# The second feed-forward layer of an attention and two-layer kernel: eight block products against seven products of block sums

### What does this kernel compute?

```python
# q, k, v: (4, 8, 576, 64) fp32; after attention x has 2304 tokens of 512 values
x = attention(q, k, v)                     # (2304, 512): pooled attention plus a local band
h = x @ moe_w_in                           # (2304, 512) @ (512, 2048)
x = (h / (1 + exp(-h))) @ moe_w_out        # (2304, 2048) @ (2048, 512)
h = x @ moe2_w_in                          # the second layer, same shapes
r = maximum(h, 0)
out = (s * (r * r) + b) @ moe2_w_out
```

### What does the change do?

The second layer's upward product is cut in 2 x 2 blocks by d_model, by pairs of d_ff blocks and by halves of a tile of 768 tokens; the downward one by pairs of d_ff blocks, by two blocks of 128 tokens and by halves of the 512 outputs. Each group of eight block products becomes seven products (Strassen's scheme in Winograd's form) of blocks or of fp32 sums of blocks: sums of tokens' blocks and of weights' blocks before, sums of the products after. Each factor, sums too, is split in high and low and multiplied in three passes as before. Upward there are 24 steps (3 tiles by 8 pairs), each of 7 x 2 x 3 matmuls with 384 moving columns; all of them come first, and the activated result (18.9 MB) goes to DRAM. Then come 9 downward tiles of 256 tokens, each of 4 groups; a group loads 0.5 MB from DRAM and is 2 x 7 x 3 matmuls with 256 moving columns. The stationary operand is a weight block upward and a block of activations downward; before, it was the same. The first layer is as before, but for the places of its weights in SBUF and for what the other engines do beside its last tile: the sums and splits of the second layer's weights and tokens.

```diff
+TP = 768
+TH = TP // 2
+NU = NT // TP
+PAIRS = NF // 2
+STEPS = NU * PAIRS
...
+LEFT = {1: 0, 2: 1, 4: 2, 5: 3, 6: 4, 7: 5, 3: 6}
+RIGHT = {1: 0, 2: 1, 3: 2, 5: 3, 6: 4, 7: 5, 4: 6}
+
+
+XORDER = [5, 1, 2, 3, 6, 7, 4]
+XSLOTS = 8
+X_LOW_VE, X_LOW_GP = [0, 1, 3, 5], [2, 4, 6]
...
+DORDER = [1, 2, 6, 5, 3, 7, 4]
...
+                def load_group(g):
+                    m, j = divmod(g, NG)
+                    n = m * TD // TP * PAIRS + (j + 1) * GROUP
+                    sp.wait_ge(even_stored, 16 * n)
+                    sp.wait_ge(odd_stored, 16 * n)
+                    if g >= 2:
+                        sp.wait_ge(g2_summed, 4 * (g - 1))
+                        sp.wait_ge(g2_raw_low, 2 * (g - 1))
+                    else:
+                        sp.wait_ge(x2_low_ve, len(X_LOW_VE) * NU)
+                        sp.wait_ge(x2_low_gp, len(X_LOW_GP) * NU)
+                    sp.dma_start(g_in[:, g % 2].rearrange("p i h n -> p (i h) n"),
+                                 g2_v[:, 2 * GROUP * j:2 * GROUP * (j + 1), m * TD:(m + 1) * TD]).then_inc(g2_loaded[g % 2], 16)
...
                         if t == N1 - 1 and b == len(BLOCKS) - 1:
 
-                            pe.wait_ge(l.g_ready, s + 2)
-                            up2(0, 0, True, T2)
+                            pe.wait_ge(l.g_ready, s + 1)
+                            for r in (5, 1, 2):
+                                up2(0, r)
...
-                def up2(t, f, first, T):
-                    l = L[1]
-                    if first:
-                        pe.wait_ge(win_ready, NF + f + 1)
-                    pe.wait_ge(l.t_ready, t * NF + f + 1)
-                    for c in range(C):
-                        if f == 0:
-                            pe.wait_ge(x2_ready, C * t + c + 1)
-                        for n, (wp, xp) in enumerate(PASSES):
-                            last = pe.matmul(pH[:, f % 2, 0:T], w_in[:, wp, c, f * P:(f + 1) * P],
-                                             x2_hl[:, xp, c, 0:T], start=c + n == 0, stop=c == C - 1 and n == 2)
-                    last.then_inc(l.h_ready, 1)
...
-                def down2(t, f, first, nj):
-                    l = L[1]
-                    if first:
-                        pe.wait_ge(wout_ready, NF + f + 1)
-                    pe.wait_ge(l.g_split, t * NF + f + 1)
-                    for j in range(nj):
-                        if f == 0 and first:
-                            pe.wait_ge(L[0].y_evac, C * N1 + j + 1)
-                        if f == 0:
-                            pe.wait_ge(l.y_evac, NJ2 * t + j + 1)
-                        for n, (gp, wp) in enumerate(PASSES):
-                            last = pe.matmul(pY[:, j, :], g_hl[:, f % RING, gp, j * P:(j + 1) * P],
-                                             w_out[:, wp, f, :], start=f + n == 0, stop=f == NF - 1 and n == 2)
-                        if f == NF - 1:
-                            last.then_inc(l.y_ready, 1)
...
+                def up2(n, r):
+                    t, i = step(n)
+                    k = XORDER.index(r)
...
+                    if r == 3:
+                        pe.wait_ge(p5_copied, n + 1)
+                    if r == 6:
+                        pe.wait_ge(p1_copied, n + 1)
+                    if r == 7:
+                        pe.wait_ge(c12_made, n + 1)
+                    if r == 4:
+                        pe.wait_ge(c22_made, n + 1)
+                    bank = b_bank(n) if r == 2 else c_bank(n) if r in (5, 3) else a_bank(n)
+                    for c in range(CH):
+                        for q, (wp, xp) in enumerate(PASSES):
+                            last = pe.matmul(bank, wc[i][:, LEFT[r], wp, c * P:(c + 1) * P], xs[:, x_slot(t, k), xp, c, :],
+                                             start=r in (1, 2, 5) and c + q == 0, stop=c == CH - 1 and q == 2,
+                                             skip_group_check=True)
+                    last.then_inc((p1_done, p2_done, p3_done, p4_done, p5_done, p6_done, p7_done)[r - 1], 1)
...
+                def down2(m, i, r):
+                    g = NG * m + i // GROUP
+                    k = DORDER.index(r)
+                    if k == 0 and i % GROUP == 0:
+                        pe.wait_ge(g2_raw_low, 2 * g + 2)
+                        pe.wait_ge(g2_sum_low_gp, g + 1)
+                        pe.wait_ge(g2_sum_low_ve, g + 1)
+                    if k == 0 and m == 0:
...
+                    for q, (gp, wp) in enumerate(PASSES):
+                        last = pe.matmul(acc(m, r), gs[g % GSLOTS][:, LEFT[r], gp, i % GROUP, :], wc[i][:, RIGHT[r], wp, :],
+                                         start=i + q + k % 2 == 0, stop=i == PAIRS - 1 and q == 2, skip_group_check=True)
+                    if i == PAIRS - 1:
+                        last.then_inc(acc_done, 1)
+                    elif k == SEVEN - 1 and i % GROUP == GROUP - 1:
+                        last.then_inc(group_used, 1)
 
                 tile1(N1 - 1, 1, None)
-                pe.wait_ge(L[0].g_ready, N1 * NF + 2)
-                tile2(0, first=True)
-                with pe.Fori(1, N2) as t:
-                    tile2(t)
-                tile2(N2, T=T2_LAST)
+                for r in (3, 6):
+                    up2(0, r)
+                for n in range(1, STEPS):
+                    for r in (5, 1):
+                        up2(n, r)
+                    up2(n - 1, 7)
+                    for r in (2, 3):
+                        up2(n, r)
+                    up2(n - 1, 4)
+                    up2(n, 6)
+                for r in DORDER[:3]:
+                    down2(0, 0, r)
+                up2(STEPS - 1, 7)
+                for r in DORDER[3:6]:
+                    down2(0, 0, r)
+                up2(STEPS - 1, 4)
+                for r in DORDER[6:]:
+                    down2(0, 0, r)
+                for m in range(ND):
+                    for i in range(PAIRS):
+                        for r in DORDER if m + i else []:
+                            down2(m, i, r)
 
 
             @block.scalar
...
+                def g_raw_high(g):
+                    slot, raw = gs[g % GSLOTS], g_in[:, g % 2]
+                    sc.wait_ge(g2_loaded[g % 2], 16 * (g // 2 + 1))
...
+                    copy(slot[:, 0:2, 0].rearrange("p s i k -> p i s k"), raw[:, :, :, 0:P]).then_inc(g2_raw_high, 1)
+                    copy(slot[:, 2, 0], raw[:, :, 1, P:TD]).then_inc(g2_raw_high, 1)
+
+                def g_sum_high(g):
+                    slot = g % GSLOTS
+                    sc.wait_ge(g2_summed, 4 * g + 4)
+                    copy(gs[slot][:, 3:SEVEN, 0], gs_f[slot][:, 3:SEVEN, 1]).then_inc(g2_sum_high, 1)
...
+                def make_c11(n):
+                    ve.wait_ge(p2_done, n + 1)
+                    ve.wait_ge(p1_copied, n + 1)
+                    if n >= E_RING:
+                        ve.wait_ge(even_stored, even_ring(n))
+                    ve.tensor_tensor(even(n)[:, 0:TH], b_bank(n), p1_kept[:], ALU.add).then_inc(c11_made, 1)
+
+                def make_c12(n):
+                    ve.wait_ge(p6_done, n + 1)
+                    ve.wait_ge(p53_copied, n + 1)
+                    ve.tensor_tensor(even(n)[:, TH:TP], a_bank(n), p53_kept[:], ALU.add).then_inc(c12_made, 1)
+
+                def make_c22(n):
+                    ve.wait_ge(p7_done, n + 1)
+                    ve.wait_ge(p5_copied, n + 1)
+                    if n >= O_RING:
+                        ve.wait_ge(odd_stored, odd_ring(n))
+                    ve.tensor_tensor(odd(n)[:, TH:TP], a_bank(n), p5_kept[:, n % 2], ALU.add).then_inc(c22_made, 1)
+
+                def scale_even(n):
+                    ve.wait_ge(even_squared, n + 1)
+                    ve.tensor_scalar(even(n), even(n), sb_col[:, 0:1], sb_col[:, 1:2], ALU.mult, ALU.add).then_inc(even_ready, 1)
...
+                def g_sums(g):
+                    slot, raw = gs_f[g % GSLOTS], g_in[:, g % 2]
+                    ve.wait_ge(g2_loaded[g % 2], 16 * (g // 2 + 1))
...
+                    a11, a12, a21, a22 = raw[:, :, 0, 0:P], raw[:, :, 1, 0:P], raw[:, :, 0, P:TD], raw[:, :, 1, P:TD]
+                    s1, s2, s3, s4 = (slot[:, m, 1] for m in range(3, SEVEN))
+                    ve.tensor_tensor(s1, a21, a22, ALU.add).then_inc(g2_summed, 1)
+                    ve.tensor_tensor(s3, a11, a21, ALU.subtract).then_inc(g2_summed, 1)
+                    ve.wait_ge(g2_summed, 4 * g + 1)
+                    ve.tensor_tensor(s2, s1, a11, ALU.subtract).then_inc(g2_summed, 1)
+                    ve.wait_ge(g2_summed, 4 * g + 3)
+                    ve.tensor_tensor(s4, a12, s2, ALU.subtract).then_inc(g2_summed, 1)
+
+                def g_low_sums(g):
+                    slot = g % GSLOTS
+                    ve.wait_ge(g2_sum_high, g + 1)
+                    split_lo(ve, gs[slot][:, 5:SEVEN, 1], gs_f[slot][:, 5:SEVEN, 1], gs[slot][:, 5:SEVEN, 0], g2_sum_low_ve)
+
+                def make_y(m):
+
```

(109 more changed lines are left out.)

641 lines of the change are left out of this document (479 added, 162 removed).

### Where does the old version spend its time?

The page is one execution under the profiler, slowest core; times in us unless marked ns, Lnnn a source line. Parts: engine busy times, 40 slices in busy tenths (PEclk is TensorE's granted clock), DMA queues, the critical chain, the costliest instruction groups (busy, mean ns, idle before and its releaser), DMA issues.

```text
span 920.1 us, 15572 instructions
## 1 busy us (share of the span) xinstructions
PE 913.7 (99%) x5937; PEld 842.1 (92%) x5937; DVE 428.5 (47%) x909; ACT 372.1 (40%) x1003; POOL 457.2 (50%) x444
## 2 busy tenths in 40 slices
PE   9999999999999999999999999999999999999998
PEld 8999999999999999999999988888888888888897
DVE  6678438557475474564646542242224223222232
ACT  6765444544545435344256532242224223322332
POOL 7888368778597696775742132222222222222122
PEclk9999999999999999999999999999999999999999
DMA  7764462543422524223045320020002000200100
GB/s 198 198 186 134 107 156 49 130 113 83 118 73 75 125 60 120 80 64 81 1 145 166 117 84 1 1 92 0 1 1 91 0 0 0 68 0 0 46 2 23
DMA packets 87121, 68.73 MB, mean 75 GB/s; under 512 B 38672, under 2 KB 72976, under 8 KB 87056
## 3 DMA queue, kind: packets, MB, share of 16 engines
q1 hardware_dynamic: 86896, 67.71, 26.9%
q10 hardware_dynamic: 160, 0.15, 0.1%
HBM read 52.76 MB, written 15.08 MB: 74 GB/s over the span
## 4 chain that ended last, share of the span: by engine, by line
PE 95%; DVE 2%; DMA 1%; SPq 1%; ACT 1%; issue 0%; POOL 0%; POOLq 0%; DVEq 0%
PE pH L953 21%; PE pY L968 21%; PE pY L883 21%; PE pH L878 20%; PE pS L694 3%; PE pS L697 1%; PE pO L764 1%; PE pH L845 1%; PE pO L720 1%; DMA stage_in<-w_in 1%; DVE w_in_hl L345 1%; PE pO L794 1%; SPq L469 0%; PE pY L906 0%; DMA g_gap<-qk 0%; PE pY L735 0%
## 5 line engine op out<-in xcount | busy, mean ns | idle before, releaser
L345 POOL TENSOR_TENSOR g_hl<-act,g_hl 128x288 fp32r<-128x288 f32 (+2 forms) x208 | 198.9, 956 | 431.7 <-ACT g_hl L994 431.7
L883 PE MATMUL pY<-g_hl,w_out_hl 128*128 128x288 f32 x1536 | 234.8, 298 | 0.0
L878 PE MATMUL pH<-x_hl,w_in_hl 128*128 128x288 f32 x1428 | 213.2, 296 | 0.0
L883 PEld LDWEIGHTS pY<-g_hl,w_out_hl 128*128 128x128 f32 x1536 | 211.3, 188 | 1.3 <-POOL g_hl L345 0.2
L953 PE MATMUL pH<-x_hl,w_in_hl 128*128 128x512 f32 (+1 forms) x960 | 208.6, 368 | 0.0
L968 PE MATMUL pY<-w_out_hl,g_hl 128*128 128x512 f32 x864 | 207.8, 390 | 0.0
L953 PEld LDWEIGHTS pH<-x_hl,w_in_hl 128*128 128x128 f32 x960 | 168.9, 188 | 31.0
L878 PEld LDWEIGHTS pH<-x_hl,w_in_hl 128*128 128x128 f32 x1428 | 196.3, 188 | 0.2 <-DVE act L1347 0.2
L968 PEld LDWEIGHTS pY<-w_out_hl,g_hl 128*128 128x128 f32 x864 | 161.2, 188 | 33.1 <-POOL g_hl L345 0.3
L994 ACT ACTIVATE g_hl<-act 128x288 fp32r<-128x288 f32 (+2 forms) x208 | 103.8, 500 | 201.7 <-DVE act L1584 104.0
L1582 DVE TENSOR_TENSOR act<-act 128x512 f32<-128x512 f32 (+1 forms) x80 | 55.5, 694 | 270.9 <-ACT act L1251 270.9
(11 more groups left out here) (158 smaller groups left out, 750.8 us busy)
## 6 DMA issues: line engine op xcount, KB each, us to landing
vd_f<-vp SPq DMA_DIRECT2D x64, 144.0 KB
qk_f<-qk SPq DMA_DIRECT2D x31, 292.0 KB, 3.6
stage_in<-w_in SPq DMA_DIRECT2D x32, 256.0 KB, 2.9
stage_out<-w_out SPq DMA_DIRECT2D x32, 256.0 KB, 3.1
v_loc<-vp SPq DMA_DIRECT2D x24, 240.0 KB, 4.8
score_bands<-act SPq DMA_DIRECT2D x42, 114.8 KB, 2.5
x_scratch<-y_sb SPq DMA_DIRECT2D x8, 576.0 KB, 3.7
out<-o_sb SPq DMA_DIRECT2D x18, 256.0 KB, 2.1
```

The costliest lines, as they stand in the source:

```text
L345: eng.tensor_tensor(lo, full, hi.bitcast(F32), ALU.subtract).then_inc(signal, 1)
L878: last = pe.matmul(pH[:, f % 2, 0:T1], w_in[:, wp, c, f * P:(f + 1) * P], x1[:, par, mp, c, :], start=c + n == 0, stop=c == C - 1 and n == 2)
L883: last = pe.matmul(pY[:, c, 0:T1], w_out[:, wp, f, c * P:(c + 1) * P], g_hl[:, f % RING, mp, 0:T1], start=f + n == 0, stop=f == NF - 1 and ...
```

### What were the times without the change?

| | |
|---|---|
| time, median of 3 runs | 920.73 us (920.43 to 920.89) |
| span of the profiled execution | 920.1 us |
| TensorE (PE) busy | 913.7 us, 99% |
| weight loads (PEld) busy | 842.1 us, 92% |
| VectorE (DVE) busy | 428.5 us, 47% |
| ScalarE (ACT) busy | 372.1 us, 40% |
| GpSimd (POOL) busy | 457.2 us, 50% |
| matmuls of up2, L953, x960 | 208.6 us, mean 368 ns |
| matmuls of down2, L968, x864 | 207.8 us, mean 390 ns |
| PE on the chain that ended last | 95% |

### What was predicted before the run?

TensorE was taken to bound the second layer, falling from 391.7 to 357 us. The sum was 920.7 - 35 + 4.5 (1.5 us longer tail, 3 us stalls) = 890 us, range 880 to 908 in 8 cases of 10.

### Faster or slower?

Slower: a run takes 3.5% more time than it did.

The changed kernel takes 953.23 us (953.08 to 953.42, 4 runs) against 920.62 us (920.43 to 920.89, 4 runs): ratio 1.035, 95% interval 1.0335 to 1.0365. The forecast was 890 us, 880 to 908. The kernel is slower, outside the range and on the other side.

A forecast was written before the change was run, and what follows sets the result against it.

The forecast's parts named there:

- 171 ns for 384 columns and 122 ns for 256: Second layer's matmul costs: upward 1008 x 171 ns = 172 us, downward 1512 x 122 ns = 184 us, 35 us less.
- short matmuls would give back a quarter of the saving: Second layer: a quarter of the 49 us saving by columns is lost to the short downward matmuls, leaving 35 us.
- VectorE's 4.2 us and GpSimd's 3.5 us fit in a group of 5.1 us: Downward groups: VectorE's and GpSimd's work fits, tightly, beside 42 matmuls; loads, four slots deep, should fit too.
- four sums at 0.49 us: Downward groups: VectorE's four sums of 256 elements at 0.49 us, part of its 4.2 us a group.
- The rival priced at 933 us: Downward: other engines or the load-to-low-part chain pace 36 groups at 6.3 us, 43 us more; any slower outcome 0.06.
- Upward, sums and activation fit in steps of 7.2 us: Upward steps of the second layer: sums and activation fit beside TensorE's matmuls in 7.2 us a step.
- for stalls it added 3 us: Stalls in the first layer's last tile, crowded by weights and sums, and where upward turns to downward: 3 us.
- the strongest way to be slower: Downward groups paced by VectorE and GpSimd slowing each other, or by the chain load, high part, sums, low part: 933 us.
- the whole slower side, 6%: Whole kernel: chance 0.06 of being slower, against 0.92 faster by over 0.2% and 0.02 within 0.2%.

### Why was the prediction wrong?

The main cause of the measured outcome: the work beside TensorE did not keep up in two stretches. VectorE prepares the weights' and tokens' sums and also recombines the products for which TensorE waits. Three things held it up: loads of downward weights that came late and stood ahead of the recombination, GpSimd working beside it, and the order of the queues. The seven products save about 39 us of matmuls (353 us instead of 391.7), and about 70 us of idle and slow TensorE time come instead. With the preparation of the downward weights left out the kernel took 915.1 us instead of 953.2. Changing only who does which elementwise work and in what order, with every product the same, brought it to 912.7 us.

- **The matmuls.** The prediction took 171 ns for 384 columns and 122 ns for 256. Measured: 171 and 119.6 ns. The worry that short matmuls would give back a quarter of the saving was a little too large (49 us by columns, 39 by the trace: a fifth). This step held.
- **The downward groups.** It said that VectorE's 4.2 us and GpSimd's 3.5 us fit in a group of 5.1 us. In the steady stretch they fit: TensorE is busy 100.00 of 100 us there and a group takes 42 x 119.6 ns = 5.0 us. But VectorE is busy 97% of it and GpSimd 79%, 4.9 and 4.0 us a group. The forecast's four sums at 0.49 us were up to 1.02 us each on average there, 3.2 us a group instead of 2.0. The rival priced at 933 us, groups paced at 6.3 us by the other engines, did not happen in the steady stretch. But groups without any reserve cannot catch up once they are late, and at the turn from upward to downward they start late. Putting the groups ahead of the last weights there changed nothing (924.7 against 924.1 us, and 913.2 against 913.3 with the squares taken off GpSimd).
- **The step that failed.** "Upward, sums and activation fit in steps of 7.2 us", and for stalls it added 3 us, naming the last tile of the first layer and the turn. The places were right and the size was not. In the last upward tile the steps that prepare downward weights took 11.1 to 13.4 us. The stalls and the low clock behind them are about 70 us: 18 in the last tile of the first layer, 9 in the upward steps, 45 in the last upward tile and at the turn. The sum was made of VectorE's times as if it ran alone, averaged over the stage, and without asking what stands ahead of what.
- **What it is made of, by runs.** Leaving out the preparation of the downward weights took 38.1 us away. That is amount, order, loads and contention together. Loads: VectorE waited 22.4 us for them in the last upward tile. They form a ring: a load waits until TensorE's last product of a step frees its place in SBUF, the weights' sums wait for the load, the recombination stands behind the sums in VectorE's queue, and TensorE's last product of the next step waits for the recombination. In one step with no slowed sum TensorE waited 3.54 us all the same. No run started the loads earlier. Order: moving the weights' sums behind the recombination in a step ended TensorE's waits for `make_c22` (16.6 us) but gained only 7.0 us, because its waits for `make_c12` grew from 5.5 to 19.2 us. Moving ScalarE's high parts one block later in the first layer's last tile gained 5.4 us. GpSimd's share: giving its splits of raw weights to VectorE gained 13.5 us, though VectorE got 17.9 us more to do; taking only the squares off GpSimd gained 12.6 us. A sum of 256 elements took 0.41 us alone and up to 2.02 us beside a GpSimd instruction; the forecast took 0.49. Those orders and the move of the splits, with one further change of order, gained 29.1 us together, where the three alone sum to 25.9.
- **The clock.** The forecast had no term for it. Behind eight waits of TensorE, of 2.75 to 5.39 us, the granted clock was at its lower level, 1.2 GHz, for a few microseconds; by the distances of the matmuls there this is some 16 of the 70 us, an estimate. With TensorE kept at work in five of the waits, by 90 matmuls whose result is overwritten, the kernel took 948.8 us, 4.4 us less. The Trainium skill, TensorE: Matmul & The Clock Gate, Part 1, says that the default state is throttled and activity releases the throttle; the trace agrees.
- **What was weighed too low.** The sentence on the strongest way to be slower named VectorE and GpSimd slowing each other, which was part of the mechanism, but put it in the downward groups and gave it, with the whole slower side, 6%. In the steady groups it was absorbed; in the upward steps and where the weights are prepared it cost time. The ring through the loads was not named.

What stays open: the fastest kernel still lies about 28 us above what the matmuls alone would leave, some 882 us (the span before, 920.1, less 391.7 and plus 353 us of second layer, and 1 us more of tail: 4.1 us behind the last matmul instead of 3.1). 14.7 us of it go with the downward weights' preparation. The rest is in the first layer's last tile and in the first groups of the downward tiles, and was not split further. Whether GpSimd's share is all contention, or in part its own shorter queue, no run separates.

### What carries over to other kernels?

When an algorithm takes matmuls away and gives sums to the other engines, add up those engines stretch by stretch, at the stretches where preparation and consumption meet, and not as a mean over a stage. Then follow the queue of the engine that releases TensorE and ask what stands ahead of the release: a wait for a load whose place TensorE itself has to free closes a ring, and the ring sets the length of the step. Allow for a VectorE instruction with two SBUF operands being held up by as much as the GpSimd instruction that may run beside it lasts: moving elementwise work off GpSimd, even onto the engine that is the bottleneck, gained 13.5 and 12.6 us. An average busy share of 67% hid all of this.

### What did the hardware show that was not expected?

- A VectorE sum of 256 elements from SBUF took 0.41 to 2.02 us in the same kernel, depending on GpSimd beside it, while the recombining sum with one PSUM operand took 544 to 558 ns in all 24 cases, 19 of them with a GpSimd instruction beside it. In-place scaling of 768 elements with one operand took 0.67 us alone and 2.30 us at most beside GpSimd.
- A matmul of 256 columns in a steady row costs 119.6 ns, one of 384 171 ns, one of 512 225.7 ns: near 0.42 ns a column and some 12 ns each, an estimate that meets the three within 2%.
- In the changed kernel the granted clock was low behind waits of TensorE of 2.75, 3.10, 3.13, 3.22, 3.54, 3.77, 4.29 and 5.39 us, and full behind waits of 1.62, 2.17, 2.30 and 2.68 us.
